# Attention pipeline: the reciprocals' block is turned in the third run instead of the last, into a score bank, and the first pair's queries are loaded in two parts

### What is the reference?

```python
def _attn_ref(q, k, v) -> np.ndarray:
    B, H, S, D = q.shape
    block = 64
    scale = 1.0 / np.sqrt(D)
    scores = scale * np.matmul(q, k.transpose(0, 1, 3, 2))
    pos = np.arange(S)
    mask = pos[:, None] // block >= pos[None, :] // block
    scores = np.where(mask, scores, -1000000000.0)
    scores = scores - np.max(scores, axis=-1, keepdims=True)
    attn = np.exp(scores)
    attn = attn / (np.sum(attn, axis=-1, keepdims=True) + 1e-09)
    return np.matmul(attn, v).astype(np.float32)

def reference(**kwargs):
    attn_out = _attn_ref(q, k, v)
    x = attn_out.transpose(0, 2, 1, 3).reshape(B, S, H * D)
    x = _moe_ref(x, ...)     # relu(xk @ w_k)**2 @ w_v, gated by sigmoid(xr @ w_r)
    return _moe2_ref(x, ...) # token mix, then channel mix
```

### Which lines change?

The reciprocals' block becomes group 4, turned in the third run of a step ahead of groups 5 and 6, into the bank that scores of block 6 use later in the run. Its copy stands on ScalarE in the second run, ahead of the exponentials of blocks 4 and 5. The other seven groups alternate between banks 4 and 5, and the last run turns only one. SyncE issues the store and reload of the reciprocals ahead of the next keys and queries, and the wait for the multiplied back rows moves from the store to the reload. VectorE does keep_back right behind keep_front, after the maximum of block 5. The first pair's queries come in two loads, and the second part is scaled after the first maximum.

```diff
--- before.py
+++ after.py
@@ -56,7 +56,9 @@
     return BLOCK * (j + 1)
 
 
-GROUPS = ((0, 1), (2, 3), (4,), (5,), (6,), (7,), (8,), (8,))
+GROUPS = ((0, 1), (2, 3), (4,), (5,), (8,), (6,), (7,), (8,))
+WITH_INVERSES = 4
+GROUP_OF = (0, 0, 1, 1, 2, 3, 5, 6, 7)
 
 
 def program(nc, qT, kT, v, mu_k, mu_r, w_kr, w_v, w_t1, w_t2, w_c1, w_c2, const, out):
@@ -152,7 +154,8 @@
         k_in = [sem(f"k_in{s}") for s in range(2)]
         v_in = [sem(f"v_in{s}") for s in range(2)]
         zeros_done, nmax_zero = sem("zeros_done"), sem("nmax_zero")
-        first_q, first_key, q_kept = sem("first_q"), sem("first_key"), sem("q_kept")
+        first_q, first_key, first_query = sem("first_q"), sem("first_key"), sem("first_query")
+        q_kept = sem("q_kept")
         s_ready, max_done, exp_done = sem("s_ready"), sem("max_done"), sem("exp_done")
         guard_done, rinv_done = sem("guard_done"), sem("rinv_done")
         inverse_out = sem("inverse_out")
@@ -223,6 +226,12 @@
             w, b = width(j), bank_of(s, j)
             return PS[:, b, 0:w] if w <= 512 else PS[:, b:b + 2, 0:w // 2]
 
+        def turned_bank_of(s, g):
+
+            if g == WITH_INVERSES:
+                return bank_of((s + 1) % 2, 6)
+            return 4 + (g - (g > WITH_INVERSES) + s) % 2
+
         EARLY, LATE = slice(0, 4), slice(4, NB + 1)
 
         def probs(j):
@@ -263,15 +272,18 @@
 
 
                 pair = it * 2 + s
-                if later(it) or s:
-                    sp.wait_ge(x_back_done, pair + XB_FREE)
-                sp.wait_ge(pt_ready, turn_count(it, s, 7) + 1 + PT_FREE)
+                if pair:
+                    sp.wait_ge(spread_in, pair * 32)
+                sp.wait_ge(pt_ready, turn_count(it, s, WITH_INVERSES) + 1 + PT_FREE)
                 sp.dma_start(inverse[s].rearrange("h (j q) -> j h q", q=BLOCK),
                              PT[DH:DH + NB, 26 * P:27 * P].rearrange("p (h q) -> p h q", h=2)).then_inc(inverse_out, 16)
 
             def inverses_in(it, s):
 
-                sp.wait_ge(inverse_out, (it * 2 + s) * 16 + 16)
+                pair = it * 2 + s
+                if pair:
+                    sp.wait_ge(x_back_done, pair + XB_FREE)
+                sp.wait_ge(inverse_out, pair * 16 + 16)
                 for h in range(2):
                     sp.dma_start(SPREAD[DH * h:DH * h + DH, :],
                                  inverse[s, h:h + 1, :].to_broadcast([DH, S])).then_inc(spread_in, 16)
@@ -285,8 +297,9 @@
                     sp.dma_start(raw[:, ws], w[:, ws]).then_inc(wb_in, 16)
 
             sp.dma_start(KR[:, 0, :, 0:4 * BLOCK], kT[0][:, :, 0:4 * BLOCK]).then_inc(first_key, 16)
-            queries(0, 0)
+            sp.dma_start(QR[:, 0, EARLY, :], qT[0][:, EARLY, :]).then_inc(first_query, 16)
             sp.dma_start(KR[:, 0, :, 4 * BLOCK:S], kT[0][:, :, 4 * BLOCK:S]).then_inc(k_in[0], 16)
+            sp.dma_start(QR[:, 0, LATE, :], qT[0][:, LATE, :]).then_inc(q_in[0], 16)
             queries(0, 1)
             keys(0, 1)
             sp.dma_start(IDF[:, :], const).then_inc(const_in, 16)
@@ -299,12 +312,12 @@
             sp.dma_start(MU[:, 1, :], mu_r.rearrange("(c p) -> p c", p=P), allow_slow_non_contiguous=True).then_inc(mu_in, 16)
             weights(0)
             for n in range(PAIRS):
+                inverses_out(*divmod(n, 2))
+                inverses_in(*divmod(n, 2))
                 if n + 3 < PAIRS:
                     keys(*divmod(n + 3, 2))
-                inverses_out(*divmod(n, 2))
                 if n + 4 < PAIRS:
                     queries(*divmod(n + 4, 2))
-                inverses_in(*divmod(n, 2))
                 if n + 2 < PAIRS:
                     values(*divmod(n + 2, 2))
                 if n % 2 and n < PAIRS - 4 or n == PAIRS - 4:
@@ -368,6 +381,8 @@
                     pe.wait_ge(k_in[0], 16)
                     pe.wait_ge(first_q, 2)
 
+                if j == 6 and pair:
+                    pe.wait_ge(pt_ready, turn_count(it, s, WITH_INVERSES) - 7 + PT_FREE)
                 pe.wait_ge(exp_done, count(it, s, j) - (2 if j in (0, 1, 2, 8) else 3) + E_FREE)
                 w, bank = width(j), bank_of(s, j)
                 for c, (lo, hi) in enumerate([(0, w)] if w <= 512 else [(0, w // 2), (w // 2, w)]):
@@ -382,18 +397,21 @@
 
                 n = turn_count(it, s, g)
                 pe.wait_ge(exp_done, count(it, s, GROUPS[g][-1]) + 1 + E_FREE)
-                pe.wait_ge(pt_ready, n - 1 + PT_FREE)
-                if g == 7:
+                if g == WITH_INVERSES:
                     pe.wait_ge(rinv_done, it * 2 + s + 1)
+                    if n < 8 * PAIRS - 8:
+                        pe.wait_ge(exp_done, count(*ahead(it, s, 1), 2) + 1 + E_FREE)
+                else:
+                    pe.wait_ge(pt_ready, n - (2 if g in (5, 6) else 1) + PT_FREE)
                 if g < 2:
                     blocks = [(j, b) for b in range(g + 1) for j in GROUPS[g]]
-                elif g < 6:
-                    blocks = [(g + 2, b) for b in range((g + 2) // 2 + 1)]
+                elif g == WITH_INVERSES:
+                    blocks = [(8, 4)]
                 else:
-                    blocks = [(8, b) for b in (range(4) if g == 6 else (4,))]
+                    blocks = [(GROUPS[g][0], b) for b in range(min(GROUPS[g][0] // 2 + 1, 4))]
                 for n, (j, b) in enumerate(blocks):
                     first = POFF[j] + P * b
-                    last = nc.tensor.matmul(PS[:, 4 + g % 2, P * n:P * n + P], PR[:, first:first + P],
+                    last = nc.tensor.matmul(PS[:, turned_bank_of(s, g), P * n:P * n + P], PR[:, first:first + P],
                                             IDF[:, :], is_transpose=True, start=True, stop=True)
                 last.then_inc(t_ready, 1)
 
@@ -428,7 +446,7 @@
 
             def step(it, s, before, more):
 
-                for gs, js in (((0, 1), (0, 1, 2, 3)), ((2, 3), (4, 5)), ((4, 5), (6, 7)), ((6, 7), (8,))):
+                for gs, js in (((0, 1), (0, 1, 2, 3)), ((2, 3), (4, 5)), ((4, 5, 6), (6, 7)), ((7,), (8,))):
                     for g in gs:
                         turn(it, s, g)
                     for j in js if more else ():
@@ -671,7 +689,6 @@
                         inverse_sums(it, s)
                     if j == 5 and before:
                         keep_front(*before)
-                    if j == 7 and before:
                         keep_back(*before)
                 if chunk is not None:
                     mix(0, [chunk])
@@ -683,11 +700,13 @@
             zeros += [PR[:, POFF[j] + width(j):POFF[j] + width(j) + BLOCK] for j in range(0, NB, 2)]
             for z in zeros:
                 nc.vector.memset(z.bitcast(F32), 0.0).then_inc(zeros_done, 1)
-            dve.wait_ge(q_in[0], 16)
-            for some in (EARLY, LATE):
-                nc.vector.tensor_scalar(QS[:, 0, some, :], QR[:, 0, some, :], DH ** -0.5, None, ALU.mult).then_inc(first_q, 1)
+            dve.wait_ge(first_query, 16)
+            nc.vector.tensor_scalar(QS[:, 0, EARLY, :], QR[:, 0, EARLY, :], DH ** -0.5, None, ALU.mult).then_inc(first_q, 1)
             for j in range(NB):
                 maximum(0, 0, j)
+                if j == 0:
+                    dve.wait_ge(q_in[0], 16)
+                    nc.vector.tensor_scalar(QS[:, 0, LATE, :], QR[:, 0, LATE, :], DH ** -0.5, None, ALU.mult).then_inc(first_q, 1)
                 if j == 2:
                     dve.wait_ge(q_in[1], 16)
                     nc.vector.tensor_scalar(QS[:, 1, :, :], QR[:, 1, :, :], DH ** -0.5, None, ALU.mult).then_inc(first_q, 1)
@@ -819,7 +838,7 @@
                 act.wait_ge(max_done, count(it, s, j) + 1)
 
 
-                act.wait_ge(t_ready, turn_count(it, s, 7 if j == 8 else max(j - 2, j // 2)) - 7 + T_FREE)
+                act.wait_ge(t_ready, turn_count(it, s, GROUP_OF[j]) - 7 + T_FREE)
                 dst = probs(j)
                 if j == 8:
                     dst = dst.rearrange("p (a b) -> p a b", a=2)
@@ -833,21 +852,21 @@
                     act.wait_ge(pv_done, pair * 2 - 1 + PV_FREE)
                 if g == 4:
                     act.wait_ge(pv_done, pair * 2 + PV_FREE)
-                if g == 7 and (later(it) or s):
+                if g == WITH_INVERSES and (later(it) or s):
                     act.wait_ge(inverse_out, pair * 16)
                 if g == 0:
-                    dst, src = PT[:, 0:2 * P], PS[:, 4, 0:2 * P]
+                    dst, src = PT[:, 0:2 * P], PS[:, turned_bank_of(s, g), 0:2 * P]
                 elif g == 1:
                     dst = PT[:, 2 * P:10 * P].rearrange("p (b x) -> p b x", b=2)[:, :, 0:2 * P]
-                    src = PS[:, 5, 0:4 * P].rearrange("p (b x) -> p b x", b=2)
-                elif g < 7:
-                    j = g + 2
+                    src = PS[:, turned_bank_of(s, g), 0:4 * P].rearrange("p (b x) -> p b x", b=2)
+                elif g == WITH_INVERSES:
+                    dst, src = PT[:, 26 * P:27 * P], PS[:, turned_bank_of(s, g), 0:P]
```

(8 more changed lines are left out.)

### Where does the old version spend its time?

The page is one execution under the profiler, slowest core; times in us unless marked ns, Lnnn a source line. Parts: engine busy times, 40 slices in busy tenths (PEclk is TensorE's granted clock), DMA queues, the critical chain, the costliest instruction groups (busy, mean ns, idle before and its releaser), DMA issues.

```text
span 787.9 us, 13313 instructions
## 1 busy us (share of the span) xinstructions
PE 773.1 (98%) x4938; PEld 679.3 (86%) x4938; DVE 309.4 (39%) x626; ACT 261.4 (33%) x660; POOL 208.3 (26%) x170
## 2 busy tenths in 40 slices
PE   8999999999999999999999999999999999999997
PEld 4555555579898989898988999999999999999997
DVE  4455556545554545555475303303212132121211
ACT  6777888853232332313114222201002011020110
POOL 0444455443444444433450098000000000000000
PEclk9999999999999999999999999999999999999999
DMA  7556665531000000000044000000000000000001
GB/s 223 156 176 195 186 181 181 167 91 48 0 0 0 0 0 0 0 0 0 0 160 161 1 1 1 1 1 40 0 40 0 0 40 0 40 0 0 40 0 40
DMA packets 26736, 42.72 MB, mean 54 GB/s; under 512 B 3664, under 2 KB 15696, under 8 KB 26704
## 3 DMA queue, kind: packets, MB, share of 16 engines
q1 hardware_dynamic: 26704, 42.29, 16.8%
HBM read 37.49 MB, written 4.79 MB: 54 GB/s over the span
## 4 chain that ended last, share of the span: by engine, by line
PE 84%; DMA 8%; issue 3%; ACT 2%; DVE 2%; SPq 1%; DVEq 0%; ACTq 0%
PE PS L351 76%; DMA SPREAD<-inverse 5%; DMA inverse<-PT 3%; PE PS L377 2%; PE PS L396 2%; ACT PT L851 1%; PE PS L424 1%; DVE NMAX L595 1%; ACT PR L826 1%; PE PS L528 1%; PE PS L410 1%; SPq L276 1%; PE PS L445 0%; PE PS L531 0%; DVE XU L799 0%
## 5 line engine op out<-in xcount | busy, mean ns | idle before, releaser
L946 ACT ACTIVATE HH<-PS 128x384 fp32r<-128x384 f32 x72 | 35.4, 492 | 239.1 <-PE PS L351 239.1
L351 PE MATMUL PS<-HH,C_LO 128*128 128x384 f32 x288 | 96.2, 334 | 0.0
L351 PE MATMUL PS<-UH,C_HI 128*128 128x384 f32 x288 | 96.2, 334 | 0.0
L351 PE MATMUL PS<-UL,C_HI 128*128 128x384 f32 x288 | 96.2, 334 | 0.0
L351 PE MATMUL PS<-UH,C_LO 128*128 128x384 f32 x288 | 96.2, 334 | 0.0
L351 PE MATMUL PS<-HH,C_HI 128*128 128x384 f32 x288 | 96.2, 334 | 0.0
L351 PE MATMUL PS<-HL,C_HI 128*128 128x384 f32 x288 | 96.2, 334 | 0.0
L791 DVE SCALAR_TENSOR_TENSOR HL<-PS,HH 128x384 fp32r<-128x384 f32 x72 | 40.1, 558 | 117.2 <-ACT HH L946 117.2
L595 DVE TENSOR_REDUCE NMAX<-PS 128x1 f32<-128x64 f32 (+2 forms) x144 | 63.5, 485 | 53.9 <-PE PS L377 53.2
L826 ACT ACTIVATE PR<-PS,NMAX 128x64 f32<-128x64 f32 (+2 forms) x144 | 75.1, 532 | 23.2 <-DVE NMAX L595 22.6
L396 PEld LDWEIGHTS PS<-IDF,PR 128*128 128x128 f32 x400 | 43.0, 140 | 35.4 <-ACT PR L826 21.9
(11 more groups left out here) (98 smaller groups left out, 1470.5 us busy)
## 6 DMA issues: line engine op xcount, KB each, us to landing
KR<-in_kT SPq DMA_DIRECT2D x15, 576.0 KB, 4.1
C_RAW<-in_w_c SPq DMA_DIRECT2D x2, 3072.0 KB, 10.6
QR<-in_qT SPq DMA_DIRECT2D x16, 320.0 KB, 3.6
SPREAD<-inverse SPq DMA_DIRECT2D x32, 144.0 KB, 3.1
VB<-in_v SPq DMA_DIRECT2D x16, 256.0 KB, 3.2
out<-XU SPq DMA_DIRECT2D x5, 768.0 KB, 3.3
WKR_RAW<-in_w_kr SPq DMA_DIRECT2D x8, 384.0 KB, 4.0
WV_RAW<-in_w_v SPq DMA_DIRECT2D x8, 256.0 KB, 4.4
```

Source lines behind the costliest of these rows:

```text
L351: last = nc.tensor.matmul(o, a, b, start=start and i == 0, stop=stop and i == n - 1)
L946: nc.scalar.activation(HH[:, f, :], PS[:, f % 3, 0:TILE], ACT.Relu).then_inc(h_hi, 1)
```

### What were the times without the change?

| | us |
|---|---|
| median of 3 runs | 786.44 |
| lowest and highest | 786.05, 788.5 |
| the profiled execution's own time | 789.7 |
| its span in the trace | 787.9 |

### What was expected?

Two about equal loops bound the attention stage, TensorE the rest; 4.3 us gained by removing the round trip, less 0.7 us for the small copy, gives -3.6 us: 782.8 us, range 780.6 to 786.2.

### Did it help?

Run time stayed within half a per cent, down by 0.34%.

| | before | changed |
|---|---|---|
| median, us | 787.15 | 785.39 |
| lowest and highest, us | 786.05, 788.75 | 783.88, 785.90 |
| executions | 13 | 13 |
| profiled execution: its time, its span, us | 789.7, 787.9 | 785.39, 783.6 |

The ratio is 0.9966, 95% interval 0.9957 to 0.9975: 0.34% faster, 1.8 us by medians of one comparison. The two profiled executions are 4.3 us apart in time and in span, which is more than the medians say: that of the kernel before is slower than all 13 timed ones, that of the changed kernel is the median one.

The account below looks back on a forecast made before the run.

Parts of the forecast that it names:

- Two loops that bind about equally: Attention stage, first 165 us: each step is bound about equally by the reciprocals' round trip and a loop without DMA.
- the loop without DMA: Attention stage: from the last turns of one step to the same turns of the next, 9.88 us.
- the loop through the round trip: Attention stage: reciprocals copied from PSUM, stored, reloaded as SPREAD, multiplied before maxima of blocks 6 to 8; should leave path wholly.
- 14 x 0.31 = 4.3 us: Attention stage: gain over fourteen steps if each falls from 10.19 us to the second loop's 9.88 us.
- The base: Whole kernel: starting time of the forecast, 786.44 us, from which the sum of -3.6 us gave 782.8 us.
- The small copy ahead of the exponential of block 4: ScalarE, attention steps: copy mostly fits into a 0.69 us wait; 0.05 us a step allowed, 0.7 us in all.
- The other way out: Attention steps: ScalarE waits in order for a late transpose, 0.5 us a step; 2.7 us lost, 789.1 us; slower 0.07.
- The split load of the first queries at nothing: Start of attention stage: costs or gains nothing, since the maxima soon wait for the second pair's queries anyway.
- SPREAD wanted 11.9 us after the exponential of block 4, against a trip of 7.5: Attention step: SPREAD wanted at about 119.8 us, turn and copy moved to 107.88 us, so the trip leaves the path.

### Why was the prediction right in direction and range, and twice too large in its gain?

**The main cause.** The reciprocals leave the critical path. Before, they were turned last in a step, and their store and reload, by way of VectorE's wait for SPREAD, held up the maxima of the next step when the trip took about 6.7 us or more (all such trips but one, in two traces); with trips of 6.4 us or less a step took 9.88 to 9.90 us. Turned in the third run, the trip has nearly 10 us (from a store at 115.93 to the use at 125.63), and in the changed kernel's trace VectorE never waits for SPREAD and no step takes over 9.97 us; fourteen steps take 137.91 us where the traced execution of before took 142.58. With the reloads of all pairs but the first taken out of the kernel before and its order of turns kept, the kernel took 785.38 us beside 788.38 us (ratio 0.9965, of seven executions in two groups), against the change's 0.9966, and its fourteen steps took 138.66 us. So the wait for the reload makes 3.9 of the 4.7 us, and the new order the other 0.75. That the trip was on the path before, and less so after, also shows with one more copy in it: fourteen steps then take 19.2 us more before and 11.6 us more after. Three parts of the change move the trip: the earlier turn, the store and reload issued ahead of the next loads, and the wait for the back rows put on the reload. No run parts them.

**Two loops that bind about equally: right.** The forecast took the loop without DMA at 9.88 us and the loop through the round trip as a little longer. Without the reloads the kernel before takes 9.90 us a step, and the changed kernel 9.85 us, each on average.

**The size of the gain: wrong, and this is the step that failed.** The forecast divided 142.6 us by 14, called the 10.19 us the step of before, and took 14 x 0.31 = 4.3 us as there to be had. That average hid five steps of 10.56 to 11.00 us among nine of 9.88 to 9.96. From trace to trace the term holds: the fourteen steps took 4.7 us less, the start 0.4 us more, and the two executions are 4.3 us apart. But the execution of before that was profiled took 789.7 us, above all of the 13 timed ones (786.05 to 788.75, median 787.15), and it stood above the three known ahead of the forecast as well. The gain read in it was then subtracted from a median of other, quicker executions, which are 2.5 us shorter than it; the measured gain is 4.3 - 2.5 = 1.8 us. That is arithmetic, as the profiled execution of the changed kernel is its median one, and it does not tell where a usual execution of before saves the 2.5 us. The stages behind took 615.8 us in both traces, so fewer long steps or an earlier start are likely, but no trace shows it. A second trace of before, of 788.96 us, again had six long steps and 142.11 us in fourteen, and it was a usual one of its own comparison, where before took 788.4 to 788.8 us. There the changed kernel with the whole query load was 3.6 us faster, the size of the forecast; in the other comparison of the full change the gain was 2.1 us. So the size of the gain hangs on which executions of before it is counted against.

**The base: 0.7 us low.** The forecast started from 786.44 us, the median of three executions; over 13 it was 787.15. This adds to the miss in the gain, 3.6 us forecast against 1.8 measured: together they put the time 2.6 us too low, 782.8 against 785.39. The measured time still lies inside the stated range, 0.8 us below its upper end.

**The small copy ahead of the exponential of block 4: nearly free, as said.** The allowance was 0.05 us a step. The exponential of block 4 starts 0.53 us after VectorE begins its maximum (105.72 against 105.19 us), and before it was 0.52 us (107.88 against 107.36). In the second half of the stage TensorE alone sets 9.78 us a step, 0.1 less than before: the 0.21 us that it waited ahead of its last turns for ScalarE's copy out of the bank are gone, and 0.12 us of issue stand there. In the first half steps take 9.93 to 9.97 us, through ScalarE's exponentials and its copy behind them, for which TensorE waits 0.26 to 0.30 us. Over the stage that is 9.85 instead of 9.88 plus 0.05 us. The other way out, by which ScalarE would wait in order for this transpose and lose 0.5 us a step, did not come: the allowance of 0.7 us in the sum was not used up at all.

**The split load of the first queries at nothing: not refuted.** The split alone on the kernel before gave 0.9992 (0.9980 to 1.0005). Undone in the changed kernel it gave 784.97 beside 785.45 us, with no difference in the ratios. In the trace the second part of the queries landed at 7.14 us, behind the second part of the keys, where the whole had been scaled from 5.13 us on before. What it saves on the first scores (4.81 instead of 5.53 us) it can lose there.

**SPREAD wanted 11.9 us after the exponential of block 4, against a trip of 7.5: right in its conclusion, too generous in its number.** The use from which it was reckoned had itself waited 1.65 us for the DMA:

```profile
109.96 0.56 DVE L628 TENSOR_TENSOR XU<-PS,SPREAD 128x384 f32<-128x384 f32 x1 [1.65 <-DMA SPREAD<-inverse]
```

In the changed kernel the use comes 9.7 to 10 us after the store. With one more copy in the trip, about 3 us, the changed kernel took 12.1 us more: SyncE issues in order, the next loads came close ahead of the next store, and such a store took 4.3 us (median) instead of 2.8.

### What carries over to other kernels?

Before a gain is read off one profile, hold the profiled execution's own time against the median: where it is slower, the excess may be the very wait that is to be removed, and that much of the gain is not there in a usual execution. List the steps one by one instead of dividing a stage by their number; a wait that is on the path only when a DMA is late shows as a few long steps among steps at the floor. Taking such a round trip off the path is worth the excess that usual executions meet, and here it went with a narrower spread: 783.88 to 786.52 us in 24 executions of the changed kernel against 785.51 to 792.3 us in 67 of before, over three comparisons.

### What was not expected of the hardware?

The same store of 4.5 KB took 2.2 us in one step and 3.4 us in another of one execution of the kernel before, and 4.6 us close behind fresh loads in the kernel with the extra copy. The changed kernel's trace hints at what it goes with: the seven stores that SyncE issued within 0.4 us after weight loads (WKR_RAW and WV_RAW) took 3.0 to 3.7 us until the reload could go, and eight of the other nine took 1.3 to 2.6 us, the first one 3.8 us. The Trainium skill, page "DMA: Bandwidth & Descriptors", section "Latency and other measured facts", puts most of a DMA's fixed cost down to the round trip to memory and says that a lighter load on the memory makes it smaller; these stores agree with that in direction, though no run isolated the load.

A late load costs more at the start than the whole change gains. In the run without reloads the queries of the second pair came 7.0 us after their issue, at 9.74 us; TensorE stood idle from 8.94 to 11.24 us, and then its granted clock fell. Busy us (with counts) of PE, PEld, DVE, ACT and POOL in each stretch, then the granted clock, DMA share and GB/s:

```profile
8.00:10.00 2.00, 0.94 (x8) 0.14 (x2) 0.24 (x1) 0.00 (x0) 0.00 (x0) 1.00 0.92 317
10.00:12.00 2.00, 0.76 (x4) 0.20 (x4) 1.98 (x5) 1.38 (x5) 0.00 (x0) 0.91 0.18 62
12.00:14.00 2.00, 2.00 (x11) 0.79 (x10) 0.84 (x2) 1.26 (x5) 0.01 (x1) 0.50 0.02 8
14.00:16.00 2.00, 2.00 (x22) 1.30 (x21) 1.03 (x3) 1.75 (x6) 1.25 (x1) 0.73 0.58 157
16.00:18.00 2.00, 1.80 (x18) 0.84 (x14) 1.25 (x6) 2.00 (x11) 0.00 (x0) 1.00 1.00 337
```

From 12 to 14 us the granted clock was 0.50, the 1.2 GHz level instead of 2.4 GHz. The first front weighing came at 21.61 us, where eight other traces have 18.2 to 19.7 us, 2 to 3 us later. The low clock explains little of it, for the kernel before with the extra copy, whose first trip comes only after this, had the same queries late (scaled from 9.47 us on), a granted clock of 1.00 in every stretch from 2 to 22 us, and its first front weighing just as late:

```profile
9.47 0.49 DVE L697 TENSOR_SCALAR QS<-QR 128x640 f32<-128x640 f32 x1 [2.39 <-DMA QR<-in_qT]
...
21.69 1.51 PE L414 MATMUL PS<-PT,VB 128*64 128x384 f32 x12
```

TensorE was idle there for 1.23 us in one piece, until 10.95 us. The Trainium skill, page "TensorE: Matmul & The Clock Gate", section "What's actually happening", says that the throttled state is the default and that activity lifts it; the trace agrees with the second half, with a mean of 0.73 from 14 to 16 us and 1.00 from 16 us on, after TensorE had been busy without a break from 12 us. The first half does not show here: the granted clock was 1.00 from the start, when TensorE had not yet done anything in this execution.
